# Attention, an MLP block and a mixer on one core: bounds on one partition, k on another queue, zeros on VectorE, twelve extra products

### Which function is being tuned?

```python
scores = scale * q @ k.T                              # per batch and head
is_global = pos[None, :] < n_global
is_local = (rel >= 0) & (rel < n_local)               # rel = query - key
dist = where(is_global & ~is_local, n_local, abs(rel))
scores = where(is_global | is_local, scores - slopes * dist, -1e9)
x = softmax(scores) @ v                               # heads side by side: (B, S, 512)
x = x + relu(layernorm(x) * g_ln @ w_ch1) @ w_ch2     # 512 -> 2048 -> 512
u = x + (relu(x.T @ w_tok1) @ w_tok2).T               # over tokens
out = u + relu(u @ w_ch1b) @ w_ch2b                   # 512 -> 1536 -> 512
```

### What does the change do?

The two bounds are loaded to one partition instead of 128. VectorE casts and fixes them there and makes the flag from them; TensorE multiplies them by a row of ones behind the transposes of q's first tile, which spreads them over 128 partitions in PSUM, and VectorE copies them back. The first load of k moves from the queue that also carries q, v and the gain to ScalarE's, behind the loads of the bounds. VectorE zeroes the first pair of q tiles and GpSimd only the second. The distances of the window are made behind the low halves of q and k. TensorE does five products of the identity by itself before q's transposes, four behind k's, and three behind the scores of the second step; their results are not used. The core of the diff, without the declarations of tiles and semaphores:

```diff
@@ -309,6 +313,8 @@
 
 
         rel_of_window, rel_of_first, key_number = (x[:, TT - 4, a:b] for a, b in ((0, W), (W, W + P), (W + P, W + 2 * P)))
+        ones = xc[0:1, 0, 0:P]
+        unkeyed, beyond0 = x[:, TT - 1, P:2 * P], x[:, TT - 1, 2 * P:3 * P]
         back_of_window, back_of_first = x[:, TT - 2, 0:W], x[:, TT - 2, W:W + P]
 
         dist_of_window, dist_of_first = x[:, TT - 3, 0:W], x[:, TT - 1, 0:P]
@@ -406,7 +412,6 @@
                              ).then_inc(dense_stored, 16)
 
             load_q(0)
-            load_k(0)
             load_v(0)
             sp.dma_start(gain[:], g_ln.partition_broadcast(P)).then_inc(gain_loaded, 16)
 
@@ -442,6 +447,7 @@
         @block.gpsimd
         def _(pool):
             nc.gpsimd.memset(warm[:], 0.0).then_inc(warm_set, 1)
+            nc.gpsimd.memset(ones, 1.0).then_inc(ones_set, 1)
             nc.gpsimd.memset(ident[:], 0.0).then_inc(iotas_ready, 1)
             pool.wait_ge(iotas_ready, 1)
             nc.gpsimd.affine_select(out=ident[:], in_=ident[:], compare_op=ALU.not_equal, fill=1.0, base=0,
@@ -461,12 +467,6 @@
             nc.gpsimd.affine_select(out=back_of_window, in_=rel, compare_op=ALU.is_ge, fill=FAR, base=P,
                                     pattern=[[-1, W]], channel_multiplier=1).then_inc(iotas_ready, 1)
 
-            def zero_q(par):
-
-                for half in (qT_hi, qT_lo):
-                    zeros = nc.gpsimd.memset(half[:, par].rearrange("p b a c -> p (b a c)").bitcast(F32), 0.0)
-                zeros.then_inc(q_zeroed, 1)
-
             def penalties(table, dist):
 
                 for pair in range(PAIRS):
@@ -474,10 +474,11 @@
                         p = nc.gpsimd.tensor_scalar(table[:, h, :], dist, slopes[h], 1.0, ALU.mult, ALU.mult)
                     p.then_inc(pen_ready, 1)
 
-            zero_q(0)
+            for half in (qT_hi, qT_lo):
+                zeros = nc.gpsimd.memset(half[:, 1].rearrange("p b a c -> p (b a c)").bitcast(F32), 0.0)
+            zeros.then_inc(q_zeroed[1], 1)
             pool.wait_ge(dist_ready, 1)
             penalties(pen0, dist_of_first)
-            zero_q(1)
             pool.wait_ge(dist_ready, 2)
             penalties(pen, dist_of_window)
             outside = outside_window(pool)
@@ -691,13 +692,26 @@
                 mm.then_inc(dense_valued, 1)
 
 
+            def warm_up(n):
+
+                for _ in range(n):
+                    pe.matmul(ps[:, O_BANK, 0:P], ident[:], ident[:], start=True, stop=True)
+
+            warm_up(5)
             turn_q(0, e_bank(0))
+            pe.wait_ge(row_ready, 1)
+            pe.wait_ge(ones_set, 1)
+            pe.matmul(ps[:, S_BANK, 0:4], ones, limit_row[0:1, :], start=True, stop=True).then_inc(limits_spread, 1)
             turn_k(0, T_BANK)
+            warm_up(4)
+            pe.wait_ge(limitf_ready, 1)
             with pe.If(outside_window(pe)):
                 dense_tiles(pe, dense_tile)
             scores(0)
             for g in range(ALONE):
                 scores(g + 1)
+                if g == 0:
+                    warm_up(3)
                 turn_probs(g)
                 if g >= 1:
                     values(g - 1)
@@ -891,7 +905,7 @@
                 act.wait_ge(q_turned, n + 1)
                 if n < 2:
 
-                    act.wait_ge(q_zeroed, n + 1)
+                    act.wait_ge(q_zeroed[n], 1)
                 for a in range(2):
                     rows = slice(a * D, (a + 1) * D)
                     c = nc.scalar.activation(qT_hi[rows, n % 2, :, a, :],
@@ -969,8 +983,10 @@
                 act.wait_ge(dense_PT_turned, i + 1)
                 nc.scalar.copy(dense_PT[:], ps[:, 0:2, 0:S // 2]).then_inc(dense_PT_copied, 1)
 
-            act.dma_start(limits[:, 0:2], n_global.partition_broadcast(P)).then_inc(limits_loaded, 16)
-            act.dma_start(limits[:, 2:4], n_local.partition_broadcast(P)).then_inc(limits_loaded, 16)
+            act.dma_start(limits[0:1, 0:2], n_global.partition_broadcast(1)).then_inc(limits_loaded, 16)
+            act.dma_start(limits[0:1, 2:4], n_local.partition_broadcast(1)).then_inc(limits_loaded, 16)
+            act.dma_start(k_raw[:].rearrange("p (h d) -> p h d", h=H),
+                          k.rearrange("b h (t p) d -> b t p h d", p=P)[0, 0]).then_inc(k_loaded, 16)
             act.wait_ge(warm_set, 1)
             nc.scalar.activation(warm[:, 1:2], warm[:, 0:1], ACT.Exp)
             copy_q(0, e_bank(0))
@@ -1071,33 +1087,35 @@
                 dve.wait_ge(prep, n_prep[0])
 
             V = nc.vector
+            for half in (qT_hi, qT_lo):
+                zeros = V.memset(half[:, 0].rearrange("p b a c -> p (b a c)").bitcast(F32), 0.0)
+            zeros.then_inc(q_zeroed[0], 1)
             dve.wait_ge(limits_loaded, 32)
-            link(V.tensor_copy(limitf[:], limits[:]))
-
-            link(V.scalar_tensor_tensor(limitf[:, 1:4:2], limitf[:, 0:4:2], 0.0, limitf[:, 1:4:2], ALU.is_lt, ALU.add))
-            link(V.scalar_tensor_tensor(limitf[:, 0:4:2], limitf[:, 1:4:2], 2.0 ** 32, limitf[:, 0:4:2],
-                                        ALU.mult, ALU.add))
+            row = limit_row[0:1, :]
+            link(V.tensor_copy(row, limits[0:1, :]))
+
+            link(V.scalar_tensor_tensor(row[:, 1:4:2], row[:, 0:4:2], 0.0, row[:, 1:4:2], ALU.is_lt, ALU.add))
+            V.scalar_tensor_tensor(row[:, 0:4:2], row[:, 1:4:2], 2.0 ** 32, row[:, 0:4:2], ALU.mult, ALU.add
+                                   ).then_inc(row_ready, 1)
+            dve.wait_ge(row_ready, 1)
+            row_ng, row_nl, outside_row = row[:, 0:1], row[:, 2:3], outsidef[0:1, :]
+
+            link(V.tensor_scalar(outside_row, row_nl, 1.0, None, ALU.is_lt))
+            link(V.scalar_tensor_tensor(outside_row, row_nl, float(MOST_LOCAL), outside_row, ALU.is_gt, ALU.add))
+            link(V.scalar_tensor_tensor(outside_row, row_ng, 0.0, outside_row, ALU.is_lt, ALU.add))
+            V.scalar_tensor_tensor(outside_flag[0:1, :], row_ng, float(MOST_GLOBAL), outside_row, ALU.is_gt, ALU.add
+                                   ).then_inc(outside_ready, 1)
+            dve.wait_ge(limits_spread, 1)
+            V.tensor_copy(limitf[:], ps[:, S_BANK, 0:4]).then_inc(limitf_ready, 1)
+            dve.wait_ge(limitf_ready, 1)
             ng, nl = limitf[:, 0:1], limitf[:, 2:3]
-
-            rel, rel0, key = back_of_window, back_of_first, key_number
-            dist, dist0 = dist_of_window, dist_of_first
-            unkeyed, beyond0, beyond = x[:, TT - 1, P:2 * P], x[:, TT - 1, 2 * P:3 * P], x[:, TT - 3, W:2 * W]
+            rel, dist, beyond = back_of_window, dist_of_window, x[:, TT - 3, W:2 * W]
             dve.wait_ge(iotas_ready, 3)
 
-            V.tensor_scalar(beyond0, rel0, nl, FAR, ALU.is_ge, ALU.mult)
-            link(V.tensor_scalar(unkeyed, key, ng, FAR, ALU.is_ge, ALU.mult))
-            link(V.tensor_tensor(beyond0, rel0, beyond0, ALU.max))
-            V.scalar_tensor_tensor(dist0, unkeyed, nl, beyond0, ALU.max, ALU.min).then_inc(dist_ready, 1)
-
-            link(V.tensor_scalar(outsidef[:], nl, 1.0, None, ALU.is_lt))
-            link(V.scalar_tensor_tensor(outsidef[:], nl, float(MOST_LOCAL), outsidef[:], ALU.is_gt, ALU.add))
-            link(V.scalar_tensor_tensor(outsidef[:], ng, 0.0, outsidef[:], ALU.is_lt, ALU.add))
-            V.scalar_tensor_tensor(outside_flag[:], ng, float(MOST_GLOBAL), outsidef[:], ALU.is_gt, ALU.add
-                                   ).then_inc(outside_ready, 1)
-
-            link(V.tensor_scalar(beyond, rel, nl, FAR, ALU.is_ge, ALU.mult))
-            V.tensor_scalar(dist[:, 0:GLOB], unkeyed[:, 0:GLOB], nl, None, ALU.max)
-            V.tensor_tensor(dist[:, GLOB:W], rel[:, GLOB:W], beyond[:, GLOB:W], ALU.max).then_inc(dist_ready, 1)
+            V.tensor_scalar(beyond0, back_of_first, nl, FAR, ALU.is_ge, ALU.mult)
+            link(V.tensor_scalar(unkeyed, key_number, ng, FAR, ALU.is_ge, ALU.mult))
+            link(V.tensor_tensor(beyond0, back_of_first, beyond0, ALU.max))
+            V.scalar_tensor_tensor(dist_of_first, unkeyed, nl, beyond0, ALU.max, ALU.min).then_inc(dist_ready, 1)
 
             LINKS = 10
 
@@ -1266,6 +1284,10 @@
 
             copy_q_lo(0, e_bank(0))
             copy_k(0, T_BANK)
+            link(V.tensor_scalar(beyond, rel, nl, FAR, ALU.is_ge, ALU.mult))
+
+            V.tensor_scalar(dist[:, 0:GLOB], unkeyed[:, 0:GLOB], nl, None, ALU.max)
+            V.tensor_tensor(dist[:, GLOB:W], rel[:, GLOB:W], beyond[:, GLOB:W], ALU.max).then_inc(dist_ready, 1)
             outside = outside_window(dve)
             with dve.If(outside):
                 dve.wait_ge(dense_iotas, 1)
```

More of the change, by code:

```diff
@@ L77, in build @@
         limits = sb("limits", [P, 4], I32)
+        limit_row = sb("limit_row", [P, 4])
         limitf = sb("limitf", [P, 4])
@@ L195, in build @@
         warm_set = sem("warm_set")
-        limits_ready = sem("limits_ready")
+        ones_set = sem("ones_set")
+        row_ready = sem("row_ready")
```

(4 more changed lines are left out.)

### Where does the old version spend its time?

How to read it: one execution, slowest core, us unless ns; L and a number is a source line. 1 busy time by engine, 2 the same in 40 slices (tenths; PEclk the granted TensorE clock), 3 DMA queues, 4 the chain that set the end, 5 groups by cost and what they waited for, 6 DMA issues and landing times.

```text
span 636.7 us, 8561 instructions
## 1 busy us (share of the span) xinstructions
PE 619.4 (97%) x3168; PEld 523.3 (82%) x3168; DVE 224.2 (35%) x515; ACT 236.8 (37%) x524; POOL 195.2 (31%) x212
## 2 busy tenths in 40 slices
PE   4999999999999999999999999999999999999997
PEld 3988788888888888888888888788888888888886
DVE  3489635243435443423331111863122212221112
ACT  3577564544444644443454445511111111111110
POOL 7445234343434343333667777400000000000000
PEclk9999999999999999999999999999999999999999
DMA  5544333342323242222545455100000100010001
GB/s 133 127 119 95 106 87 99 84 116 82 100 83 100 82 107 61 77 71 68 142 142 146 143 139 147 51 0 1 1 0 1 66 0 0 0 66 1 1 0 66
DMA packets 81590, 46.38 MB, mean 73 GB/s; under 512 B 39953, under 2 KB 72209, under 8 KB 81553
## 3 DMA queue, kind: packets, MB, share of 16 engines
q1 hardware_dynamic: 81264, 45.89, 26.1%
q10 hardware_dynamic: 288, 0.00, 0.0%
HBM read 42.73 MB, written 3.15 MB: 72 GB/s over the span
## 4 chain that ended last, share of the span: by engine, by line
PE 90%; DVE 4%; issue 2%; DMA 1%; ACT 1%; POOL 1%; ACTq 0%; DVEq 0%
PE ps L566 27%; PE ps L568 27%; PE ps L567 27%; PE ps L658 4%; PE ps L636 3%; DVE probs L1157 1%; PE ps L576 1%; PE ps L785 1%; PE ps L582 1%; PE ps L588 1%; DMA limits<-in_n_local 1%; POOL w_lo_a L504 1%; DVE qT_lo L1167 1%; DMA stage<-in_moe_w_ch 0%; ACT probs L921 0%
## 5 line engine op out<-in xcount | busy, mean ns | idle before, releaser
L504 POOL TENSOR_TENSOR w_lo_a<-stage,w_hi_a 128x512 fp32r<-128x512 f32 x94 | 121.8, 1317 | 168.5 <-ACT w_hi_a L887 167.8
L566 PE MATMUL ps<-xT_hi,w_hi_a 128*128 128x512 f32 (+1 forms) x240 | 96.6, 403 | 0.9 <-DVE xT_lo L1221 0.5
L566 PE MATMUL ps<-w_hi_a,hT_hi 128*128 128x512 f32 x232 | 94.0, 405 | 0.0
L568 PE MATMUL ps<-xT_hi,w_lo_a 128*128 128x512 f32 (+1 forms) x240 | 93.9, 391 | 0.0
L567 PE MATMUL ps<-xT_lo,w_hi_a 128*128 128x512 f32 (+1 forms) x240 | 93.4, 389 | 0.0
L568 PE MATMUL ps<-w_hi_a,hT_lo 128*128 128x512 f32 x232 | 90.8, 391 | 0.0
L567 PE MATMUL ps<-w_lo_a,hT_hi 128*128 128x512 f32 x232 | 90.7, 391 | 0.0
L1025 ACT ACTIVATE hT_hi<-ps 128x512 fp32r<-128x512 f32 x36 | 21.5, 598 | 170.2 <-PE ps L568 170.2
L1328 DVE SCALAR_TENSOR_TENSOR hT_lo<-ps,hT_hi 128x512 fp32r<-128x512 f32 x36 | 24.9, 691 | 149.4 <-ACT hT_hi L1025 149.4
L1236 DVE SCALAR_TENSOR_TENSOR hT_lo<-ps,hT_hi 128x512 fp32r<-128x512 f32 x48 | 33.2, 691 | 120.8 <-ACT hT_hi L957 120.8
L957 ACT ACTIVATE hT_hi<-ps 128x512 fp32r<-128x512 f32 x48 | 28.7, 598 | 113.0 <-PE ps L568 113.0
(11 more groups left out here) (105 smaller groups left out, 987.0 us busy)
## 6 DMA issues: line engine op xcount, KB each, us to landing
stage<-in_moe_w_ch SPq DMA_DIRECT2D x120, 256.0 KB, 2.9
q_raw<-in_q SPq DMA_DIRECT2D x12, 256.0 KB, 3.1
k_raw<-in_k SPq DMA_DIRECT2D x12, 256.0 KB, 3.1
vt<-in_v SPq DMA_DIRECT2D x12, 256.0 KB, 3.3
out<-x SPq DMA_DIRECT2D x12, 256.0 KB, 2.1
stage<-in_moe_w_tok SPq DMA_DIRECT2D x6, 256.0 KB, 2.8
gain<-in_moe_g_ln SPq DMA_DIRECT2D x1, 256.0 KB, 5.0
limits<-in_n_global ACTq DMA_DIRECT2D x1, 1.0 KB, 3.3
```

The source lines that it names most:

```text
L504: nc.gpsimd.tensor_tensor(w_lo(u), stage[:, u % 3, :], w_hi(u).bitcast(F32), ALU.subtract).then_inc(split, 1)
L566: pe.matmul(dst, a_hi, b_hi, start=first, stop=False)
L568: return pe.matmul(dst, a_lo, b_hi, start=False, stop=last)
```

### How fast was the old version?

| | before |
|---|---|
| median of 3 runs (lowest to highest) | 637.5 us (636.86 to 637.52) |
| profiled execution's own time | 638.45 us |
| its span | 636.7 us |
| TensorE busy | 619.4 us (97%) |
| VectorE, ScalarE, GpSimd busy | 224.2, 236.8, 195.2 us |
| granted TensorE clock | 1.0 |

### What was predicted before the run?

VectorE's queue was taken to bound the opening and TensorE everything from the first score product on. 1.3 to 1.8 us gained less 0.3 lost gave about 1.2 us: 636.3 us, range 635.4 to 637.5.

### What happened to the run time?

Change in run time: -0.42%.

The changed kernel takes 634.72 us (median of 5 runs, 633.6 to 636.21) where the kernel before takes 637.5 (636.86 to 638.21). The ratio is 0.9958, with a 95% interval from 0.994 to 0.9976: 2.8 us faster, against 1.2 us forecast, and outside the forecast range of 635.4 to 637.5.

A forecast was written before the change was run, and what follows sets the result against it.

The forecast's parts named there:

- VectorE's queue was late, and taking the flag and the window's distances out of it would start the scores 1.3 to 1.8 us earlier: Opening: the flag's 0.9 us and the window's 0.9 us leave VectorE's path; scores start 1.8 us earlier, or about 1.3.
- The bounds land about a microsecond earlier: Opening: bounds on one partition land about a microsecond earlier and come back through TensorE near 5.9 us, after q's transposes.
- k is later on its new queue: Opening: k leaves behind bounds, about 0.6 us later; transposes 1 to 1.4 us later than 6.22 cut gain to 1.3.
- The gain reaches the end, because TensorE is the bound from there: After the first score product: TensorE busy 33.3 of 35 us from 15 to 50 us, so opening gains reach the end.
- The last three products take 0.65 us and cost 0.3: Before the probabilities' transposes: 0.22 us each, 0.65 together, where the pause is 0.24, so about 0.3 us is lost.
- The clock is at 1.00 already, so warming buys nothing: TensorE's granted clock is 1.00 already, so warming it with extra products gains no time.

### Why was the prediction wrong?

The main cause of the outcome is the head start of the opening: the first score product starts 1.58 us earlier (9.80 against 11.38 us), and with the opening changed but none of the twelve products the kernel took 636.14 us, 1.5 us less than before (ratio 0.9976, 0.9966 to 0.9986). The rest, about 1.3 us, comes with the twelve extra products of TensorE, which the prediction had counted as a loss of 0.3 us: with them the changed kernel took 634.72 and, timed again, 635.12 us (ratios 0.9958, 0.994 to 0.9976, and 0.9954, 0.9941 to 0.9967; the intervals with and without the products just touch).

Point by point:

- *VectorE's queue was late, and taking the flag and the window's distances out of it would start the scores 1.3 to 1.8 us earlier.* Right: 1.58 us, and 1.85 in a second trace (9.53 us). The way there differed a little. The four distance operations start at 6.17 us against 6.26 before, so the earlier bounds only paid for their trip through TensorE; all of the gain is that q's low half follows those four directly (7.29 against 9.13 us). The flag's operations are not behind it but ahead of the four (5.33 to 6.02 us), in the time that the trip through TensorE takes.
- *The bounds land about a microsecond earlier.* They do (4.14 against 5.67 us), but the gain shrinks on VectorE: the cast of four numbers took 0.79 us where it took 0.17 before. It ended at 4.93 us, when GpSimd was done with its zeros (3.96 to 4.91).
- *k is later on its new queue.* Right in the profiled execution: its transposes start 0.9 us later, and the high half made VectorE wait 0.30 us. In a second trace of the same kernel they start only 0.28 us later (6.50 us), and the first score product at 9.53. With k put back in the first queue the first score product started at 9.53 us, yet the kernel took 635.83 us (ratio 0.9968, 0.9955 to 0.998), no measurable difference from the changed kernel.
- *The gain reaches the end, because TensorE is the bound from there.* Right but for 0.3 us: the lead was 2.61 us near 55 us and 2.33 us at the last hidden layer. (Some 0.5 us of it go with one slow operation of VectorE in the trace of the kernel before.)
- *The last three products take 0.65 us and cost 0.3.* Mis-sized: each float32 product of the identity is two records, and the three hold TensorE from 12.39 to 13.78 us. They delay the transposes by about 0.95 us against the head start.
- *The clock is at 1.00 already, so warming buys nothing.* This is the step that failed. The column said 1.00 from the start, but the products of the kernel before went at 0.21 us until 28 us and at 0.12 us from 28.95. The same trace held the evidence, for products of one size, 256 columns. In the four traces that have both the new opening and all twelve products the fast pace came between 9.9 and 16.1 us; in the four others (the kernel before, with and without the products, and the new opening without the products or without the last three) between 24.4 and 29.6 us. While the pace is fast, TensorE's part of the chain takes little more than half the time: from the first transposes of probabilities to k's third tile the lead grew from 0.63 to 2.05 us.

That the early pace is what saves the 1.3 us is argued and not shown. The one profiled execution without the products, slow until 24.4 us, was ahead by 2.67 us at k's third tile, more than the 2.05 and 2.28 us of the two with them: it had not paid the 0.95 us, and its clock did not fall.

Of what the fast pace brings, not all was kept. TensorE waits 1.68 us for q's second low half (until 20.61 us), the granted clock falls to 0.50 and the pace to 0.22 us, for some 3.5 us. With this stretch filled by seven more products the clock stayed at 1.00 and the kernel took 633.18 us (ratio 0.9941, 0.9924 to 0.9958, which overlaps that of the changed kernel; in its trace the fast pace had also come earlier, at 9.9 us). And with the old opening the products bring nothing: the kernel before with the same twelve products took 637.64 us (ratio 0.9999, 0.9989 to 1.001). In its profiled execution, the slowest of 12, TensorE still waited until 11.18 us for its first scores, and the fast pace came at 29.6 us. But ten of the 12 have a granted clock of 0.994 to 0.997 as the mean over the whole execution, as the three traces with the fall near 22 us have (0.997), where the kernel before has 0.999 or 1.000 in 42 of 44; so in most of them the pace seems to have come early and fallen again. Why that gained nothing there stays open.

What else stays open: how the 1.3 us is shared out among the twelve products. Without the last three the kernel took 635.34 us (ratio 0.9966, 0.9954 to 0.9978), which can't be told from either side. The moment of the rise also moves between executions of one program, and each kernel has only one or two traces, and they differ by as much as the effect (the profiled executions of the changed kernel were its slowest); so the medians carry the size, and the traces show only that the pace comes early and falls again.

The clock's two levels fit the Trainium skill, page "TensorE: Matmul & The Clock Gate", section "What's actually happening": "the default state is throttled, and activity releases the throttle." The traces agree: 0.21 us a product at first, with 0.50 recorded when that pace returned (1.2 GHz), and 0.12 us later (2.4 GHz).

### What carries over to other kernels?

Read TensorE's pace from the starts of products that follow each other, not from the clock column alone: 1.00 stood over 0.21 us and over 0.12 us for the same product. Work without use, put where TensorE would wait, can pay (2.7 to 2.9 us together with the shorter opening, 1.5 us without it) and can bring nothing (ratio 0.9999 with the old opening); the traces here don't say beforehand which, so time it. Before a trace stands for a kernel, compare its time and mean clock with those of the other executions: two of the traces here were not typical. On an opening that one engine's queue sets, look at what of that queue the first product needs, and move the rest behind it or into a wait: here 1.8 us of VectorE's work, half of it each way.

### What was not expected of the hardware?

A cast of four numbers on one partition took VectorE until GpSimd had finished a memset. In all six traces with the new opening it ends at 4.92 to 4.93 us, whenever it starts. In the second trace of the changed kernel:

```profile
3.70 1.22 DVE L1095 CAST limit_row<-limits 1x4 f32<-1x4 int32 x1 [0.68 <-DMA limits<-in_n_local]
3.96 0.95 POOL L478 MEMSET qT_lo<- 128x1024 f32 x1
```

3.70 + 1.22 and 3.96 + 0.95 both end near 4.92; with k back it was 3.41 + 1.51, and in the first trace 4.14 + 0.79. The Trainium skill, page "SBUF — State Buffer", section "Who interferes with whom", says that casts and copies of VectorE can take the pair of ports that it shares with GpSimd, and that the engine that comes second then waits; these rows agree, though no run took the memset away. They show one thing that the page doesn't state: the memset ahead of this one ran from 3.07 to 4.02 us, so the cast, which came at 3.70, was held through a second memset that began after it.

A like case further on is in the kernel before, where VectorE's centring of a tile took 1.31 us in one of twelve places, beside GpSimd's split of a weight, and 0.75 us in all others:

```profile
46.80 1.28 POOL L504 TENSOR_TENSOR w_lo_a<-stage,w_hi_a 128x512 fp32r<-128x512 f32 x1
...
47.32 1.31 DVE L1213 SCALAR_TENSOR_TENSOR xc<-x,moments,gain 128x512 f32<-128x512 f32 x1
```

In both traces of the changed kernel all twelve took 0.75 us; in four of the other five traces one took 0.97 to 1.16 us. In the profiled pair the lead of the changed kernel grows there by about half a microsecond (2.06 us at the scores at 47.18 us of the kernel before, 2.62 at those at 55.23), about what the operation took longer (1.31 less 0.75); how often an execution has it, no run shows.
